# Order of the Gram image and the inverse in a chunked delta rule, with early keys, another engine for the first solve, and identity products

**Profile.** The page is one execution under the profiler, slowest core; times in us unless marked ns, Lnnn a source line. Parts: engine busy times, 40 slices in busy tenths (PEclk is TensorE's granted clock), DMA queues, the critical chain, the costliest instruction groups (busy, mean ns, idle before and its releaser), DMA issues. The chain is left out here.

```text
span 1433.6 us, 33339 instructions
## 1 busy us (share of the span) xinstructions
PE 1271.2 (89%) x14328; PEld 1211.0 (84%) x14329; DVE 468.2 (33%) x1038; ACT 360.5 (25%) x726; POOL 436.7 (30%) x554
## 2 busy tenths in 40 slices
PE   4579888788931999999999999996899999999998
PEld 4579888787930999999989999995798989898987
DVE  5132332325225222222222222223433443343432
ACT  3021222121212222222212222223223333332332
POOL 3323442234735742525151733332310101110000
PEclk9586988877655999999999999998899999999999
DMA  4344444443546223131303223131211111110000
GB/s 146 76 105 108 118 109 114 104 99 83 171 155 230 95 100 132 48 132 44 132 33 132 99 76 132 44 132 61 72 34 34 33 33 33 36 30 22 6 17 22
DMA packets 124113, 121.24 MB, mean 85 GB/s; under 512 B 81312, under 2 KB 105232, under 8 KB 123632
## 3 DMA queue, kind: packets, MB, share of 16 engines
q1 hardware_dynamic: 107216, 60.01, 15.4%
q0 software_dynamic: 12624, 47.19, 9.7%
q10 hardware_dynamic: 4176, 12.58, 2.6%
HBM read 74.93 MB, written 44.83 MB: 84 GB/s over the span
## 5 line engine op out<-in xcount | busy, mean ns | idle before, releaser
L1162 DVE SCALAR_TENSOR_TENSOR hlo<-mbank,hhi 128x256 fp32r<-128x256 f32 x232 | 98.6, 425 | 354.4 <-ACT hhi L1115 354.4
L1115 ACT ACTIVATE hhi<-mbank 128x256 fp32r<-128x256 f32 x232 | 89.2, 384 | 368.5 <-PE mbank L1201 368.5
L1051 POOL TENSOR_TENSOR whi<-raw,unit 128x6144 fp32r<-128x6144 f32 x8 | 83.4, 10423 | 278.4 <-PE mbank L1214 264.9
L1214 PE MATMUL mbank<-whi,hhi 128*128 128x384 f32 x464 | 162.2, 350 | 0.0
L1214 PE MATMUL mbank<-wlo,hhi 128*128 128x384 f32 x464 | 157.8, 340 | 0.0
L1214 PE MATMUL mbank<-whi,hlo 128*128 128x384 f32 x464 | 156.8, 338 | 0.0
L1396 DVE SCALAR_TENSOR_TENSOR xall<-xall,mbank 128x512 f32<-128x512 f32 x96 | 66.1, 689 | 237.3 <-ACT xall L1332 237.3
L1294 POOL DMA_INDIRECT xall<-expert_out,slots x48 | 48.2, 1004 | 288.4 <-DVE xall L1355 227.4
L1332 ACT ACTIVATE xall<-mbank,three 128x512 f32<-128x512 f32 x96 | 66.1, 689 | 269.1 <-PE mbank L1431 269.1
L1445 PE MATMUL mbank<-whi,ghi 128*128 128x384 f32 x384 | 131.2, 342 | 0.2
L1445 PE MATMUL mbank<-wlo,ghi 128*128 128x384 f32 x384 | 129.8, 338 | 0.0
(11 more groups left out here) (214 smaller groups left out, 2115.6 us busy)
## 6 DMA issues: line engine op xcount, KB each, us to landing
raw<-in_moe_w POOLq DMA_DIRECT2D x14, 1536.0 KB, 9.4
xin<-expert_in SPq DMA_DIRECT2D x30, 384.0 KB, 3.2
expert_out<-yb SPq DMA_DIRECT2D x29, 384.0 KB, 2.5
gram_image<-KK SPq DMA_DIRECT2D x24, 256.0 KB, 3.2
inverse_blocks<-F SPq DMA_DIRECT2D x12, 512.0 KB, 2.9
qT<-in_q ACTq DMA_DIRECT2D x9, 512.0 KB, 6.1
out<-xall SPq DMA_DIRECT2D x48, 96.0 KB, 2.1
kin<-in_k ACTq DMA_DIRECT2D x10, 384.0 KB, 3.2
```

The lines of the kernel that those rows point to most:

```text
L1051: nc.gpsimd.tensor_tensor(whi[par][:, :], raw[:, :], unit[:, 0:1].to_broadcast([P, WC]), ALU.mult).then_inc(hi_split, 1)
L1115: nc.scalar.activation(hhi[:, f, :], bank[b][:, 0:TE], ACT.Relu).then_inc(hhi_done[b], 1)
L1162: nc.vector.scalar_tensor_tensor(out=hlo[:, f, :], in0=bank[b][:, 0:TE], scalar=0.0, in1=hhi[:, f, :].bitcast(F32), op0=ALU.max, op1=ALU.s ...
L1214: last = nc.tensor.matmul(bank[6 + r][:, 0:DM], h[:, f, r * P:(r + 1) * P], w[par][:, WH + f * DM:WH + (f + 1) * DM], start=(f == 0 and n ...
```

**Timings so far.**

| | before |
|---|---|
| median of 3 runs | 1434.99 us (1426.4 to 1435.4) |
| the profiled execution | 1435.34 us, span 1433.6 us |
| mean granted clock of TensorE | 0.908 |
| busy: PE, DVE, ACT, POOL | 89%, 33%, 25%, 30% |
| clock granted, 30 to 60 us | 0.65 |
| clock granted, 180 to 210 us | 0.83 |
| PE busy of 30 us, 180 to 210 us | 25.31 us |
| clock granted, 480 to 510 us (experts) | 1.00 |

**Reference program.**

```python
def _attn_ref(q, k, v, beta):
    k_n = k / (np.linalg.norm(k, axis=-1, keepdims=True) + 1e-06)
    state = np.zeros((B, H, D, D), dtype=np.float32)
    for t in range(S):
        kt, vt, bt = (k_n[:, :, t], v[:, :, t], beta[:, :, t, None])
        y[:, :, t] = np.einsum('bhd,bhde->bhe', q[:, :, t], state)
        v_old = np.einsum('bhde,bhd->bhe', state, kt)
        state = state + bt[:, :, :, None] * np.einsum('bhd,bhe->bhde', kt, vt - v_old)
    return y

def reference(**kwargs):
    x = _attn_ref(q, k, v, beta)          # (4, 8, 768, 48), reshaped to 3072 x 384
    # experts: noisy logits, the best two of 8, out += weight * (relu(x @ w1[e]) @ w2[e])
    x = _moe_ref(x, ...)
    h = x @ w_in                          # 384 x 2048
    g = h * np.clip(h + 3.0, 0.0, 6.0) / 6.0
    return g @ w_out                      # 2048 x 384
```

**Modification.** The sync queue sends the Gram image of chunk `c + 3` and reads its blocks ahead of the inverse of chunk `c + 2`. The keys of chunks 0 to 2 are loaded and normalised before the loop, with a third key buffer. The solve is a function that runs for chunk 0 on VectorE and for the others on GpSimd. The zeroing of the buffers goes from VectorE to GpSimd. TensorE gets products of the identity matrix into a spare part of a bank (`fill`): 24 and twice 8 around the first merge, and twice 8 in each of the last three chunks, where no keys are left. The loads of keys in the loop stay in ScalarE's queue, one chunk later in number.

```diff
             load_k(sp, 0)
             load_k(sp, 1)
+            load_k(sp, 2)
             sp.dma_start(bs[:, :, :], beta).then_inc(beta_in, 16)
             load_q(sp, 0)
+            load_q(sp, 1)
             load_v(sp, 0)
-            load_q(sp, 1)
-            load_v(sp, 1)
-            load_q(sp, 2)
-            sp.dma_start(rt["wgn"][:, :, :], gate).then_inc(gate_in, 16)
-            sp.dma_start(rt["nz"][:, :, :], noise).then_inc(noise_in, 16)
 
             for c in range(FIRST, NCH):
                 x, y = c + 3, c + 2
+                if there(x):
+                    sp.wait_ge(kk_ready, BP * (x + 1))
+                    wait(sp, diag_in[(x - 1) % 2], 16 * NBK * ((x + 1) // 2))
+                    gram_out(x)
+                if there(x):
+                    wait(sp, solved, x - 1)
+                    sp.wait_ge(kk_out, 32 * (x + 1))
+                    gram_blocks_in(x)
+                if x == 0:
+                    load_v(sp, 1)
+                    load_q(sp, 2)
+                    sp.dma_start(rt["wgn"][:, :, :], gate).then_inc(gate_in, 16)
+                    sp.dma_start(rt["nz"][:, :, :], noise).then_inc(noise_in, 16)
                 if there(y):
-                    wait(sp, solved, y + 1)
+                    sp.wait_ge(solved, y + 1)
                     if y < 2:
                         sp.wait_ge(blocks_zeroed, 2 * y + 2)
                     wait(sp, inv_in[(y - 1) % 2], 32 * NBK * ((y + 1) // 2))
                     inverse_out(y)
+                if there(y):
                     if c >= 0:
                         sp.wait_ge(x0_mm, BP * (c + 1))
                     sp.wait_ge(inv_out, 16 * (y + 1))
                     inverse_blocks_in(y)
-                if there(x):
-                    sp.wait_ge(kk_ready, BP * (x + 1))
-                    wait(sp, diag_in[(x - 1) % 2], 16 * NBK * ((x + 1) // 2))
-                    gram_out(x)
-                    wait(sp, solved, x - 1)
-                    sp.wait_ge(kk_out, 32 * (x + 1))
-                    gram_blocks_in(x)
...
+        def solve(eng, E_, x, step, at):
+
+            A, f, fn = Ain[x % 2], F[x % 2][:, 0, :, 0:BK], F[x % 2][:, 1, :, 0:BK]
+            eng.wait_ge(diag_in[x % 2], 16 * NBK * (x // 2 + 1))
+            wait(eng, inv_out, 16 * (x - 1))
...
+            for j in range(BK - 1):
...
+            eng.wait_ge(step, at + STEPS)
+            if x > 0:
+                wait(eng, solved, x)
+            E_.tensor_copy(fn.rearrange("p t s -> p s t"), f).then_inc(solved, 1)
...
+            for x in range(1, NCH):
+                solve(pool, nc.gpsimd, x, solve_step, STEPS * (x - 1))
...
+            for x in range(2):
+                squares(x)
+                roots(x)
             for c in range(FIRST, NCH):
-                if c == FIRST:
-                    squares(0)
-                    roots(0)
...
-                if there(c + 6) and c + 6 >= 2:
-                    act.wait_ge(kn_ready, c + 5)
-                    load_k(act, c + 6)
+                if there(c + 5) and c + 5 >= 3:
+                    act.wait_ge(kn_ready, c + 3)
+                    load_k(act, c + 5)
...
-            for i in range(2):
-                V.memset(inv[i][:, :, :, :], 0.0).then_inc(blocks_zeroed, 1)
-                V.memset(F[i][:, :, :, BK:2 * BK], 0.0).then_inc(blocks_zeroed, 1)
-            V.memset(zero[:, :], 0.0).then_inc(zero_made, 1)
+            for x in range(3):
+                sums(x)
+                normalise(x)
+            dve.wait_ge(masks_made, 12)
+            solve(dve, V, 0, solve0_step, 0)
...
+            FILL, WARM = 4, 24
+
+            def fill(n, b, start):
+                for x in range(n):
+                    mm(banks[b][:, DM + 32:512], ident[:, :], ident[:, DM + 32 - 512:], start=start, stop=True, skip_group_check=True)
...
                 if there(c + 3):
                     turn_k(c + 3)
+                elif c >= 0:
+                    fill(2 * FILL, YB + 1, True)
...
                 if there(c + 3):
                     k_k(c + 3)
+                elif c >= 0:
+                    fill(2 * FILL, YB + 1, False)
...
+                if c == -1:
+                    fill(WARM, YB + 1, True)
                 if there(c + 1):
                     merge_gram(c + 1)
                 if c >= 0 and there(c + 2):
                     k_q(c + 2)
+                elif c == -1:
+                    fill(2 * FILL, YB + 1, True)
                 if there(c + 1):
                     merge_left(c + 1)
                 if 0 <= c < NCH - 1:
                     turn_y(c)
+                elif c == -1:
+                    fill(2 * FILL, YB + 1, True)
                 if there(c + 1):
                     couple(c + 1)
```

More of the change, by code:

```diff
@@ L143, in attention @@
         XB, YB, TB, GB = (0, 2, 4, 6)
-        kin = [sb(f"kin{i}", [P, U, D]) for i in range(2)]
+        kin = [sb(f"kin{i}", [P, U, D]) for i in range(3)]
         vin = [sb(f"vin{i}", [P, U, D]) for i in range(2)]
@@ L173, in attention @@
         F = [sb(f"F{i}", [P, 2, BK, 2 * BK]) for i in range(2)]
-        fprod = sb("fprod", [P, BK * BK])
+        fprod = [sb(f"fprod{i}", [P, BK * BK]) for i in range(2)]
         zero = sb("zero", [P, DM])
@@ L183, in attention @@
         rt["posx"] = rt["noisy"]
-        k_in = [sem(f"k_in{i}") for i in range(2)]
+        k_in = [sem(f"k_in{i}") for i in range(3)]
         v_in = [sem(f"v_in{i}") for i in range(2)]
@@ L200, in attention @@
         solve_step = sem("solve_step")
+        solve0_step = sem("solve0_step")
         solved = sem("solved")
@@ L263, in load_k @@
         def load_k(eng, x):
-            eng.dma_start(kin[x % 2][:, :, :], k[x]).then_inc(k_in[x % 2], 16)
+            eng.dma_start(kin[x % 3][:, :, :], k[x]).then_inc(k_in[x % 3], 16)
         def load_v(eng, x):
@@ L270, in load_q @@
             eng.dma_start(qT[x % 3][:, :, :], q[x]).then_inc(q_in[x % 3], 16)
+        STEPS = 2 * BK
+        def solve(eng, E_, x, step, at):
+            A, f, fn = Ain[x % 2], F[x % 2][:, 0, :, 0:BK], F[x % 2][:, 1, :, 0:BK]
+            eng.wait_ge(diag_in[x % 2], 16 * NBK * (x // 2 + 1))
+            wait(eng, inv_out, 16 * (x - 1))
+            E_.tensor_tensor(A[:, :, :], A[:, :, :], bneg[:, x, :].unsqueeze(2).to_broadcast([P, BK, BK]), ALU.mult).then_inc(step, 1)
+            E_.tensor_tensor(f, id16[:, :, :], bs[:, x, :].unsqueeze(2).to_broadcast([P, BK, BK]), ALU.mult).then_inc(step, 1)
+            pr_of = fprod[min(x, 1)]
+            for j in range(BK - 1):
+                kk, ii = j + 1, BK - 1 - j
+                pr = pr_of[:, 0:kk * ii].rearrange("p (k i) -> p k i", i=ii)
+                eng.wait_ge(step, at + 2 + 2 * j)
+                E_.tensor_tensor(pr, A[:, j + 1:BK, j].unsqueeze(1).to_broadcast([P, kk, ii]),
+                                 f[:, 0:kk, j].unsqueeze(2).to_broadcast([P, kk, ii]), ALU.mult).then_inc(step, 1)
+                eng.wait_ge(step, at + 3 + 2 * j)
+                E_.tensor_tensor(f[:, 0:kk, j + 1:BK], f[:, 0:kk, j + 1:BK], pr, ALU.add).then_inc(step, 1)
+            eng.wait_ge(step, at + STEPS)
+            if x > 0:
+                wait(eng, solved, x)
+            E_.tensor_copy(fn.rearrange("p t s -> p s t"), f).then_inc(solved, 1)
         block = ctx.enter_context(nc.Block())
@@ L361, in _ @@
             pool.wait_ge(masks_made, 7)
+            for i in range(2):
+                nc.gpsimd.memset(inv[i][:, :, :, :], 0.0).then_inc(blocks_zeroed, 1)
+                nc.gpsimd.memset(F[i][:, :, :, BK:2 * BK], 0.0).then_inc(blocks_zeroed, 1)
+            nc.gpsimd.memset(zero[:, :], 0.0).then_inc(zero_made, 1)
             for half in range(2):
@@ L417, in squares @@
             def squares(x):
-                act.wait_ge(k_in[x % 2], 16 * (x // 2 + 1))
+                act.wait_ge(k_in[x % 3], 16 * (x // 3 + 1))
                 wait(act, sums_done, x)
                 nc.scalar.activation(sq[:, :, :].rearrange("p u d -> p (u d)"),
-                                     kin[x % 2][:, :, :].rearrange("p u d -> p (u d)"), ACT.Square).then_inc(square_done, 1)
+                                     kin[x % 3][:, :, :].rearrange("p u d -> p (u d)"), ACT.Square).then_inc(square_done, 1)
             def roots(x):
@@ L436, in _ @@
                                        ).then_inc(kT_ready, 1)
-                if there(c + 4) and c > FIRST:
+                if c == -3:
+                    squares(2)
+                    roots(2)
+                if there(c + 4) and c > -2:
                     squares(c + 4)
@@ L508, in normalise @@
                 for bp in range(BP):
-                    last = V.tensor_tensor(kn[x % 4][:, :, bp, 0:D], kin[x % 2][:, H * bp:H * bp + H, :],
+                    last = V.tensor_tensor(kn[x % 4][:, :, bp, 0:D], kin[x % 3][:, H * bp:H * bp + H, :],
                                            rn[:, H * bp:H * bp + H].unsqueeze(2).to_broadcast([P, H, D]), ALU.mult)
@@ L550, in _ @@
```

(6 more changed lines are left out.)

**After the run.** The edit saved 3.1% of the run time.

| | before | after |
|---|---|---|
| median | 1434.19 us (1426.4 to 1435.4, 4 runs) | 1386.82 us (1385.9 to 1397.66, 4 runs) |
| ratio, 95% interval | | 0.9692 [0.9639, 0.9745] |
| the profiled execution | 1435.34 us, span 1433.6 us | 1385.98 us, span 1384.2 us |
| mean granted clock of TensorE | 0.908 | 0.946 |

The kernel is 47 us faster; 1370 us was forecast, with a range of 1348 to 1394. In the two profiled executions the whole difference lies in the attention stage: the first matmul of what follows it starts at 418.96 us before and at 369.52 us after, 49.4 us sooner, and the spans differ by the same 49.4 us.

The account below looks back on a forecast made before the run. The prediction took a ring through GpSimd and the sync queue, not TensorE's work, as the bound. Its sum, 1435 - 58 - 6 + 3, gave about 1374 us, lowered to 1370 us for the clock; range 1348 to 1394.

Parts of the forecast that it names:

- this ring: Recurrence, each chunk: GpSimd's solve, inverse out and in, then next Gram image; 29.3 us a turn, 6.9 us of it the inverse.
- A wait is paid a second time in the clock: TensorE at the merge: after a long wait the same 64 matmuls take 3.63 us instead of 2.06 us.
- eleven at 5.3 us, 58 us: Attention recurrence: eleven chunks, each 5.3 us shorter once the inverse is off the ring, give 58 us.
- A further 4 us: Whole kernel: the sum of about 1374 us was lowered to 1370 us because fewer waits keep the clock up.
- The start: First merge: chunk 0's solve on VectorE and the keys taken early bring it forward by an estimated 6 us.
- The identity products at the end: Last chunks: the identity products cost about 3 us net and partly hide in waits.
- The 24 us for a chunk: TensorE per chunk after the change: 21.8 us of work without the wait, taken as 24 us with issue gaps and short waits.
- The rival: Sync queue: waiting for the Gram image delivers the inverse just as late, about 1432 us; within 1% was given 0.05.

**Why the prediction was right, and where its sum was off.**

**The main cause, stated and shown.** The Gram image ahead of the inverse in the sync queue makes the kernel faster, and it alone does. With this order alone put into the kernel before, it took 1386.1 us, ratio 0.9666 [0.9613, 0.9719]; with the whole change 1386.8 us, 0.9692 [0.9639, 0.9745]; with everything else of the change but the old order 1435.4 us, 1.0006 [0.9984, 1.0028]. Before, GpSimd's solve, the inverse's way out and in, and the next Gram image followed one another in a ring of 29.3 us per chunk; after, the inverse goes out every 23.1 us and no merge waits for it. The prediction named this ring, and the direction and the range (1348 to 1394 us) were right.

**A wait is paid a second time in the clock, as the prediction said.** In the eight turns from chunk 1 to chunk 9 the same matmuls, some 5,845, kept TensorE busy 207.5 us before and 186.6 us after (clock 0.82 and 0.97 of 2.4 GHz), and its idle time fell from 39.5 to 18.4 us: 21 us each. With the order alone busy time fell by 17.8 us and idle time by 12.2 us in these turns. The Trainium skill, page "TensorE: Matmul & The Clock Gate", section "HAM oscillation — how this bites in real kernels", describes the same pattern, a wait for a transfer after which the next matmuls run at half rate; the trace agrees, with 3.63 us for the 64 matmuls of a merge after a wait of 7.59 us and 2.06 us after one of 0.74 us.

**The step that was off is the number of chunks in the gain: eleven at 5.3 us, 58 us.** The size per chunk was right in these two profiles, 30.9 us before and 25.7 us after, 5.2 us less. But only the eight turns from chunk 1 to chunk 9 got it, 41.7 us. The first chunk, from the first merge on, gained 7.0 us. The last three gained nothing: they took 88.1 us before and 89.7 us after. The prediction counted turns of the queue, from the first inverse to the last. The last inverse indeed leaves 75 us sooner (362.67 to 287.50 us), but in the last chunks of the kernel before no merge waited for the inverse any more: its nine waits end with the one at 315 us. So there was no such wait to take away; TensorE worked there at a granted clock of 0.67, waited 4.5 us for VectorE, and sat idle for 16.1 us behind its last matmul. That these chunks cannot gain is not shown, though: with the order alone they took 77.3 us, at a clock of 0.79, and the eight turns gained 30.0 us instead of 41.7. Between kernels and executions the gain moves from one stretch to the other with the clock, and what sets the clock in the last chunks stays open.

**A further 4 us were taken off because fewer waits keep the clock up.** That gain was in the sum already: the 21.8 us of work for a chunk had been read where the granted clock was 1.00 (76.52 to 98.33 us before), while the 29.3 us that it was set against came from turns at a mean clock of about 0.82.

**The start was put at 6 us and brought 2.3 us at the first merge.** Without identity products the first merge started at 43.91 us instead of 48.95 us, 5 us sooner, which is what the early keys and the solve on VectorE give in that profile. The identity products ahead of it, 48 matmuls of 5.6 us in the trace (24 as written), hold it up by 2.7 us. Whether the clock returns this is not shown: chunk 1 started at 77.49 us without any of them, and with them at 74.55 us in one profile and at 78.01 us in another of the same instructions up to there. With the old order none of this reached the end of the kernel.

**The identity products at the end were put at 3 us net, without a row to show it.** In the profiles the last three chunks take 89.7 us with and 86.7 us without them, 3 us, though they fill 15.5 us of TensorE. In the timed runs their cost cannot be told from nothing: with them the ratio to the kernel before is 0.9692 [0.9639, 0.9745]; without any identity product the kernel took 1388.7 us, 0.9667 [0.9615, 0.972]; with only those of the last three chunks gone 1398.7 us, 0.973 [0.9689, 0.9772]. All these intervals overlap.

**The 24 us for a chunk were a little low: 25.7 us.** The prediction read 21.8 us of TensorE's work off one chunk and added 2.2 us for gaps and short waits. The allowance held: 18.4 us idle in eight turns are 2.3 us for each. The work was too low: 186.6 us busy are 23.3 us for each, at a mean clock of 0.97, and even turns at a clock of 1.00 were busy for 22.5 to 23.1 us. What fills the idle time is new: waits "issue", in which nothing in the profile holds TensorE, rose from 4.5 to 15.5 us in the eight turns (23.4 us with the order alone). Some are followed by a low clock, as two stretches of the profile after show, before and after a gap that ends at 183.30 us (columns: us, busy time of TensorE, its loads, VectorE, ScalarE, GpSimd, then clock, DMA share, GB/s):

```profile
178.00:183.30 5.30, 3.65 (x86) 3.51 (x84) 2.06 (x5) 2.08 (x4) 4.26 (x14) 1.00 0.93 116
183.30:190.90 7.60, 7.60 (x191) 7.39 (x192) 0.56 (x1) 0.48 (x1) 1.92 (x7) 0.58 0.22 61
```

TensorE was idle for 1.65 of the 5.30 us before, and then ran 7.6 us at a mean of 0.58.

**The rival did not occur.** It said that the queue, which now waits for the Gram image to land ahead of the inverse, delivers the inverse just as late, for about 1432 us. The queue does wait so, but the inverse is then no longer urgent: no merge after the first waits for it, neither with the whole change nor with the order alone.

**What to carry to other kernels.**

When one queue carries both a result that is needed a whole turn later and the input of the next dependent step, send the input first; the order of two groups of DMAs was worth 47 us here, and the pieces that were built around it nothing that could be measured. Before multiplying a gain per turn by the number of turns, read from the waits in which turns the limit that is removed really sets the pace: here nine of twelve merges waited for it, and none in the last three chunks. One profile can mislead on where a gain lies: the same instructions took 205.3 us in one execution and 217.3 us in another. Once waits are gone, look for what is left, here pauses in TensorE's own instruction stream.

**What the runs showed of the hardware that I had not expected.**

With no waits left, TensorE pauses at regular places of its instruction stream. The pauses of the timeline after, in chunks 0 and 1:

```profile
67.75 0.94 PE L724 MATMUL bank<-inv,KK 64*64 64x32 f32 x25 [0.17 <-issue]
...
71.64 1.00 PE L733 MATMUL bank<-G,inv 64*64 64x32 f32 x26 [0.27 <-issue]
...
76.06 1.14 PE L628 MATMUL bank<-St,kT 64*64 64x48 f32 x33 [0.38 <-issue]
...
82.07 1.65 PE L636 MATMUL bank<-St,qT 64*64 64x48 f32 x55 [0.31 <-issue]
```

Counted over the lines between them, 127, 127 and 126 matmuls lie from one pause to the next, each with one weight load: about 256 instructions. And a pause stands at the same instruction in other executions, only its length differs. The product with the state in chunk 1, in the kernel after and in the one that loads only a part of the later chunks' keys, values and queries, breaks off after the same 31 matmuls; in chunk 3, in the kernel before and in the one with the order alone, after the same 46:

```profile
74.55 1.13 PE L628 MATMUL bank<-St,kT 64*64 64x48 f32 x31
76.06 1.14 PE L628 MATMUL bank<-St,kT 64*64 64x48 f32 x33 [0.38 <-issue]
```

```profile
74.66 1.13 PE L631 MATMUL bank<-St,kT 64*64 64x48 f32 x31
...
76.96 1.90 PE L631 MATMUL bank<-St,kT 64*64 64x48 f32 x33 [1.17 <-issue]
```

```profile
147.89 1.41 PE L615 MATMUL bank<-St,kT 64*64 64x48 f32 x46
149.55 0.78 PE L615 MATMUL bank<-St,kT 64*64 64x48 f32 x18 [0.25 <-issue]
```

```profile
135.68 1.41 PE L615 MATMUL bank<-St,kT 64*64 64x48 f32 x46
...
137.69 0.78 PE L615 MATMUL bank<-St,kT 64*64 64x48 f32 x18 [0.60 <-issue]
```

Where instructions are taken out, the place moves by their number. Without identity products 80 matmuls fewer run ahead of chunk 1, and the pause stands in the last step of the merge (L743), 17 + 31 = 48 matmuls ahead of where it stood in the product with the state, about 127 - 80; that product (L628) then runs unbroken:

```profile
75.41 0.94 PE L743 MATMUL bank<-inv,KK 32*32 32x32 f32 x47
77.12 0.44 PE L743 MATMUL bank<-inv,KK 32*32 32x32 f32 x17 [0.77 <-issue]
77.49 1.88 PE L628 MATMUL bank<-St,kT 64*64 64x48 f32 x64
```

With 2 of 16 slices of keys and values and 1 of 8 of the queries loaded, the first of these pauses is longer (1.17 us) than with full loads (0.38 us), which fits the measurement that less traffic does not remove them (13.8 us instead of 15.5 us in the eight turns). The queue that the profile calls "instruction" moved 46 packets, 0.75 MB, in the eight turns after, about 16 KB each; TensorE ran 11,679 matmuls and weight loads in them, 254 for each packet. The Trainium skill, page "Runtime: NRT & Kernel Launch", section "Instruction fetch mechanics", says that an engine's instructions are refilled in blocks of 16 KiB, 256 instructions, and that the cost of crossing such a boundary is mostly hidden. The trace agrees with the spacing; if the pauses are this cost, it was hidden before (4.5 us in 247 us) and less so after (15.5 us in 205 us). That the pauses are the wait for such a block is argued from place and spacing and not shown by a run that changes the fetch; this wasn't tried. Nor is it known what sets their length, which differs at the same place from one execution to the next.
